# Attention's first unit with k's groups in another order and features times values group by group; a softmax with one maximum for each part of the tokens

### What is the reference?

```python
def phi(x):                                   # attention, 4 batches x 8 heads, 576 tokens, width 64
    proj = x @ w_phi                          # 64 -> 128
    proj = proj - max(abs(proj), axis=-1)
    return concat([exp(proj), exp(-proj)])
kv, z = phi(k).T @ v, phi(k).sum(tokens)
x = (phi(q) @ kv) / (phi(q) @ z + 1e-6)       # x: 2304 x 512

logits = x @ moe_phi                          # 2304 x 32 slots
d = exp(logits - logits.max(0)); d /= d.sum(0) + 1e-9
slot_input = d.T @ x                          # 8 experts x 4 slots x 512
slot_out = relu(slot_input @ w1) @ w2         # per expert
c = exp(logits - logits.max(1)); c /= c.sum(1) + 1e-9
x = c @ slot_out

P = balanced(exp(x @ w_gate - max))           # 8 rounds of rows and columns
out = sum over experts of P[:, e] * (relu(x @ w1[e]) @ w2[e])
```

### What was edited?

In the first unit k's groups are taken in the order 1, 0, 2, with a load for each, and features times values are computed for one group at a time, between the projections of q, into two banks; the fillers there are gone. In the softmax each row of the logits (a band and a slot) is cut at 256 of its 576 tokens; each part has its own maximum, its own exponentials, its own transposes and its own sum of products (banks 2 and 3), and both are brought to the common maximum by two factors at the end. ScalarE's copies of the logits come after the factors. The transposes of the combine weights are spread: two of five groups stay where they were, three come after the experts' second layer.

```diff
+def tiles_of(u, which, g):
+    return (1, 0, 2)[g] if u == which == 0 else g
...
+            sp.dma_start(kT[:, GT * P:2 * GT * P], k[0][:, GT * P:2 * GT * P]).then_inc(first_loaded[0], 16)
+            sp.dma_start(kT[:, :GT * P], k[0][:, :GT * P]).then_inc(first_loaded[1], 16)
+            sp.dma_start(kT[:, 2 * GT * P:], k[0][:, 2 * GT * P:]).then_inc(k_loaded, 16)
...
+        def kv_bank(u, r):
+            return ps[6] if u == 0 and r == 1 else ps[4]
...
+            def kv_group(g):
+                pe.wait_ge(k_feat, g + 1)
+                if g == 0:
+                    pe.wait_ge(v_loaded, 16)
+                for r in range(2):
+                    for c in range(2):
+                        ins = kv_tiles(0, r, c, ((4, 3, 5), (0, 1, 2), (6, 7, 8))[g])
+                    if g == NG - 1:
+                        ins.then_inc(kv_ready, 1)
...
+            for g in range(NG):
+                project(0, 0, g)
+            project(0, 1, 0)
+            kv_group(0)
+            project(0, 1, 1)
+            kv_group(1)
+            project(0, 1, 2)
+            t_shifted(0, 0)
+            kv_group(2)
+            for u in range(1, U):
                 project(u, 0, 0)
+                t_shifted(u - 1, 1)
+                if u > 1:
                     kv(u - 1, 1, 1)
...
-            A(ex_l[:, :S // 2], ps[4][:, :S // 2], ACT.Exp, bias=sm[:, 1:2], accum_out=sm[:, 2:3]).then_inc(d_exp, 1)
-            A(ex_l[:, S // 2:S], ps[5][:, :S // 2], ACT.Exp, bias=sm[:, 1:2], accum_out=sm[:, 3:4])
...
+            A(ex_l[:, :CUT], ps[4][:, :CUT], ACT.Exp, bias=sm[:, 1:2], accum_out=sm[:, 2:3]).then_inc(d_exp, 1)
+            act.wait_ge(cmax_found, 2)
+            A(ex_l[:, CUT:S], ps[5][:, :S - CUT], ACT.Exp, bias=sm[:, 30:31], accum_out=sm[:, 3:4])
+            A(ex_l[:, S:S + LEFT], ps[5][:, BT * P - CUT:S - CUT], ACT.Exp, bias=sm[:, 30:31]).then_inc(d_exp, 1)
...
+            A(sm[:, 24:25], ps[1][:, 0:1], ACT.Exp, bias=sm[:, 25:26])
+            A(sm[:, 31:32], ps[1][:, 0:1], ACT.Exp, bias=sm[:, 26:27]).then_inc(group_scaled, 1)
...
+            act.wait_ge(spart_half, 1)
             act.wait_ge(dsum_inverted, 1)
+            A(spart[:, :], ps[2][:, :], ACT.Copy, scale=sm[:, 27:28]).then_inc(part_scaled, 1)
...
+            dve.wait_ge(spart_ready, 1)
+            dve.wait_ge(part_scaled, 1)
+            V.scalar_tensor_tensor(out=spart[:, :], in0=ps[3][:, :], scalar=sm[:, 32:33], in1=spart[:, :], op0=ALU.mult, op1=ALU.add).then_inc(spart_stored, 1)
...
-            keep_warm(8, ps[3])
+            keep_warm(2, ps[1])
...
+            pe.wait_ge(d_exp, 1)
+            by_token(ex_l, (0, 1)).then_inc(dtok_ready, 1)
             pe.wait_ge(cmax_stored, 1)
             TR(ps[0][0:1, 0:P], sm[:, 0:1], ident[:, :]).then_inc(cmax_row, 1)
-            keep_warm(6, ps[3])
+            keep_warm(4, ps[1])
             pe.wait_ge(d_stored, 1)
+            token_products(0, 2)
+            pe.wait_ge(d_exp, 2)
+            by_token(ex_l, (2, 3, 4)).then_inc(dtok_ready, 1)
+            token_products(1, 2).then_inc(spart_half, 1)
+            pe.wait_ge(cmax_negated, 1)
+            M(ps[1][:, 0:1], rowt[0:1, :], one1[:, :], start=True, stop=True).then_inc(cmax_spread, 1)
             pe.wait_ge(d_stored, 2)
+            token_products(2, 3)
+            pe.wait_ge(group_summed, 1)
+            M(ps[1][:, 8:9], gsel[:, :], sm[:, 28:29], start=True, stop=True).then_inc(dsum_ready, 1)
+            token_products(3, 3)
...
             ins.then_inc(spart_ready, 1)
...
+                    combine_transposed(3)
+                    combine_transposed(4)
+            combine_transposed(0)
+            combine_transposed(1)
             so_transposed(1)
-            keep_warm(2, ps[2])
+            pe.wait_ge(ct_stored, 1)
+            combine_transposed(2)
             pe.wait_ge(st_act, 1)
```

More of the change, by code:

```diff
@@ L37 @@
 LEFT = S - BT * P
+CUT = 2 * P
 PARTS = [range(0, 3), range(3, 6), range(6, 8)]
@@ L44 @@
 FIRST_BANKS = [0, 1, 2, 5, 6, 0, 1, 2]
+COMBINE_BANKS = [2, 3, 0, 6, 1]
 HB = 3
@@ L175, in build @@
         wphi_loaded, routing_loaded = sem("wphi_loaded"), sem("routing_loaded")
-        first_loaded = sem("first_loaded")
+        first_loaded = [sem("first_loaded0"), sem("first_loaded1")]
         q_loaded, k_loaded, v_loaded = sem("q_loaded"), sem("k_loaded"), sem("v_loaded")
@@ L192, in build @@
         dtok_ready, group_scaled, group_summed = sem("dtok_ready"), sem("group_scaled"), sem("group_summed")
+        part_scaled = sem("part_scaled")
         ltok_ready, ltok_shift = sem("ltok_ready"), sem("ltok_shift")
@@ L407, in kv_out @@
                 act.wait_ge(kv_ready, 2 * u + r + 1)
-                A(kv_sb[u % 2][:, r, :, :], ps[4][:, :2 * PVW].rearrange("p (c d) -> p c d", c=2), ACT.Copy).then_inc(kv_stored, 1)
+                A(kv_sb[u % 2][:, r, :, :], kv_bank(u, r)[:, :2 * PVW].rearrange("p (c d) -> p c d", c=2), ACT.Copy).then_inc(kv_stored, 1)
             def q_features(u, g, half):
@@ L419, in k_features @@
                 act.wait_ge(shifted, 2 * NG * u + g + 1)
-                x = kp[:, :, GT * g:GT * (g + 1), 0, :]
-                A(kp[:, :, GT * g:GT * (g + 1), 1, :], x, ACT.Exp, scale=-1.0)
+                t = GT * tiles_of(u, 0, g)
+                x = kp[:, :, t:t + GT, 0, :]
+                A(kp[:, :, t:t + GT, 1, :], x, ACT.Exp, scale=-1.0)
                 A(x, x, ACT.Exp).then_inc(k_feat, 1)
@@ L444, in _ @@
             act.wait_ge(cmax_found, 1)
-            A(ex_l[:, :S // 2], ps[4][:, :S // 2], ACT.Exp, bias=sm[:, 1:2], accum_out=sm[:, 2:3]).then_inc(d_exp, 1)
-            A(ex_l[:, S // 2:S], ps[5][:, :S // 2], ACT.Exp, bias=sm[:, 1:2], accum_out=sm[:, 3:4])
[L447 to L451, removed]
+            A(ex_l[:, :CUT], ps[4][:, :CUT], ACT.Exp, bias=sm[:, 1:2], accum_out=sm[:, 2:3]).then_inc(d_exp, 1)
+            act.wait_ge(cmax_found, 2)
+            A(ex_l[:, CUT:S], ps[5][:, :S - CUT], ACT.Exp, bias=sm[:, 30:31], accum_out=sm[:, 3:4])
+            A(ex_l[:, S:S + LEFT], ps[5][:, BT * P - CUT:S - CUT], ACT.Exp, bias=sm[:, 30:31]).then_inc(d_exp, 1)
             act.wait_ge(cmax_spread, 1)
             act.wait_ge(cmax_stored, 1)
-            A(sm[:, 24:25], ps[1][:, 0:1], ACT.Exp, bias=sm[:, 0:1]).then_inc(group_scaled, 1)
-            act.wait_ge(spart_ready, 1)
+            A(sm[:, 24:25], ps[1][:, 0:1], ACT.Exp, bias=sm[:, 25:26])
+            A(sm[:, 31:32], ps[1][:, 0:1], ACT.Exp, bias=sm[:, 26:27]).then_inc(group_scaled, 1)
+            A(lg[:, :CUT], ps[4][:, :CUT], ACT.Copy)
+            A(lg[:, CUT:S], ps[5][:, :S - CUT], ACT.Copy)
+            A(lg[:, S:S + LEFT], ps[5][:, BT * P - CUT:S - CUT], ACT.Copy).then_inc(lg_act, 1)
+            act.wait_ge(spart_half, 1)
             act.wait_ge(dsum_inverted, 1)
-            A(spart[:, :], ps[2][:, :], ACT.Copy, scale=sm[:, 27:28]).then_inc(spart_stored, 1)
+            A(spart[:, :], ps[2][:, :], ACT.Copy, scale=sm[:, 27:28]).then_inc(part_scaled, 1)
             act.wait_ge(ltok_shift, 1)
@@ L467, in _, with combine_stored @@
                 A(hT[hf][:, 0:4, :], ps[2 * hf][:, :], ACT.Copy).then_inc(ht_act, 1)
-            for j, bank in enumerate((2, 3, 6, 7)):
-                act.wait_ge(ctt_ready, j + 1)
-                A(ct[:, 512 * j:512 * j + 512], ps[bank][:, :], ACT.Copy).then_inc(ct_act, 1)
+            def combine_stored(j, order):
+                act.wait_ge(ctt_ready, order)
+                A(ct[:, 512 * j:512 * j + 512], ps[COMBINE_BANKS[j]][:, :], ACT.Copy).then_inc(ct_act, 1)
+            combine_stored(3, 1)
             act.wait_ge(chunk_used, CHUNKS + 16)
             A(so[0][:, :], ps[4][:, :], ACT.Copy).then_inc(so_act, 1)
+            combine_stored(0, 3)
+            combine_stored(1, 4)
             act.wait_ge(st_ready, 2)
             A(st_view(1), st_psum(1), ACT.Copy).then_inc(st_act, 1)
+            combine_stored(2, 5)
             act.wait_ge(chunk_used, 2 * CHUNKS)
@@ L568, in shift @@
                 src = pj[use % 2][:, :, :GT * P].rearrange("p r (t f) -> p r t f", t=GT)
-                dst = dq[:, (NG * u + g) % 2, :, :, :] if which else kp[:, :, GT * g:GT * (g + 1), 0, :]
+                t = GT * tiles_of(u, which, g)
+                dst = dq[:, (NG * u + g) % 2, :, :, :] if which else kp[:, :, t:t + GT, 0, :]
                 V.tensor_tensor(dst, src, mx[:, use % 2, :, :].unsqueeze(3).broadcast_to([P, 2, GT, P]), ALU.subtract).then_inc(shifted, 1)
@@ L637, in _, with two_tiles @@
             dve.wait_ge(lgp_ready, 1)
-            V.reduce_max(sm[:, 25:26], ps[4][:, :S // 2], AX.X)
+            link(V.reduce_max(sm[:, 25:26], ps[4][:, :CUT], AX.X))
+            V.tensor_scalar(sm[:, 1:2], sm[:, 25:26], -1.0, None, ALU.mult).then_inc(cmax_found, 1)
             dve.wait_ge(lgp_ready, 2)
-            link(V.reduce_max(sm[:, 26:27], ps[5][:, :S // 2], AX.X))
-            V.tensor_scalar(sm[:, 1:2], sm[:, 25:26], sm[:, 26:27], -1.0, ALU.max, ALU.mult).then_inc(cmax_found, 1)
```

(125 more changed lines are left out.)

2 lines of the change are left out of this document (removed).

### What did one profiled run look like?

One profiled execution on the slowest core, in us unless ns is written; L12 is line 12 of the kernel. 1 busy time (PEld: TensorE's weight loads), 2 busy tenths in 40 slices (PEclk: granted clock), 3 DMA queues, 4 the chain that ended last, 5 costly groups with the idle time before them and its releaser, 6 DMA issues.

```text
span 1089.5 us, 18920 instructions
## 1 busy us (share of the span) xinstructions
PE 1078.8 (99%) x7791; PEld 880.8 (81%) x7791; DVE 482.5 (44%) x945; ACT 312.3 (29%) x674; POOL 8.4 (1%) x20
## 2 busy tenths in 40 slices
PE   9999999999999999999999999999999999999998
PEld 8899964576788888888888888888888888888886
DVE  6888843424653443334334432433344333433332
ACT  5566531412122332222213221322222222221210
POOL 1000000100000000000000000000000000000000
PEclk9999999999999999999999999999999999999999
DMA  7676379947340110011001100110011001001111
GB/s 256 232 254 232 108 253 391 382 153 224 109 104 29 30 49 1 1 39 39 1 1 39 39 1 3 39 39 1 1 41 38 1 1 49 11 1 39 39 49 48
DMA packets 35348, 91.64 MB, mean 84 GB/s; under 512 B 5184, under 2 KB 5440, under 8 KB 35264
## 3 DMA queue, kind: packets, MB, share of 16 engines
q1 hardware_dynamic: 35264, 90.42, 24.6%
HBM read 82.02 MB, written 4.72 MB: 80 GB/s over the span
## 4 chain that ended last, share of the span: by engine, by line
PE 97%; DMA 1%; DVE 0%; issue 0%; ACT 0%; SPq 0%; POOL 0%; POOLq 0%
PE ps L1177 24%; PE ps L1176 24%; PE ps L1175 24%; PE pj L1157 6%; PE pj L837 4%; PE ps L868 4%; PE ps L899 3%; DMA w2first<-in_moe_w_dram 1%; PE ps L1110 1%; PE ps L1039 1%; PE ps L852 1%; PE pj L914 1%; PE ps L822 1%; PE ps L1070 0%; PE ps L890 0%; PE ps L926 0%
## 5 line engine op out<-in xcount | busy, mean ns | idle before, releaser
L1177 PE MATMUL ps<-w2hl,hsp 128*128 128x512 f32 x1152 | 452.1, 392 | 0.0
L1176 PE MATMUL ps<-w2hl,hsp 128*128 128x512 f32 x1152 | 450.6, 391 | 0.0
L1175 PE MATMUL ps<-w2hl,hsp 128*128 128x512 f32 x1152 | 449.2, 390 | 0.0
L757 DVE SCALAR_TENSOR_TENSOR hsp<-pj,hsp 128x384 fp32r<-128x384 f32 x382 | 190.8, 551 | 520.5 <-ACT hsp L495 520.4
L495 ACT ACTIVATE hsp<-pj 128x384 fp32r<-128x384 f32 x382 | 162.0, 492 | 647.5 <-PE pj L1157 647.5
L1177 PEld LDWEIGHTS ps<-w2hl,hsp 128*128 128x128 f32 x1152 | 216.2, 188 | 45.9
L1175 PEld LDWEIGHTS ps<-w2hl,hsp 128*128 128x128 f32 x1152 | 216.4, 188 | 43.1 <-DVE hsp L757 0.8
L1176 PEld LDWEIGHTS ps<-w2hl,hsp 128*128 128x128 f32 x1152 | 216.2, 188 | 42.0
L765 DVE SCALAR_TENSOR_TENSOR acc<-ps,p_cur,acc 128x512 f32<-128x512 f32 x126 | 93.5, 742 | 12.8 <-PE ps L1177 12.8
L1157 PE MATMUL pj<-ct,a_cur 128*128 128x384 f32 x288 | 68.2, 338 | 0.0
L1157 PEld LDWEIGHTS pj<-ct,a_cur 128*128 128x128 f32 x288 | 53.2, 187 | 9.4
(11 more groups left out here) (167 smaller groups left out, 498.8 us busy)
## 6 DMA issues: line engine op xcount, KB each, us to landing
wslot<-in_moe_w_dram SPq DMA_DIRECT2D x68, 512.0 KB, 6.5
w1late<-in_moe_w_dram SPq DMA_DIRECT2D x56, 256.0 KB, 5.2
w2raw<-in_moe_w_dram SPq DMA_DIRECT2D x56, 256.0 KB, 2.7
vb<-in_v_dram SPq DMA_DIRECT2D x8, 650.0 KB, 4.0
qT<-in_q_dram SPq DMA_DIRECT2D x8, 576.0 KB, 3.7
out_dram<-acc SPq DMA_DIRECT2D x16, 256.0 KB, 2.0
kT<-in_k_dram SPq DMA_DIRECT2D x7, 576.0 KB, 6.2
a_all<-ast SPq DMA_DIRECT2D x28, 128.0 KB, 2.3
```

Source lines behind the costliest of these rows:

```text
L757: V.scalar_tensor_tensor(out=hsp[par][:, 1, ft, :], in0=hidden_bank(n, ft)[:, :CH], scalar=0.0, in1=hsp[par][:, 0, ft, :].bitcast(FP32), o ...
L1175: M(ps[4 + tt][:, :], hi, w[:, 0, ft, :], start=(ft == 0), stop=False)
L1176: M(ps[4 + tt][:, :], hi, w[:, 1, ft, :], start=False, stop=False)
L1177: ins = M(ps[4 + tt][:, :], lo, w[:, 0, ft, :], start=False, stop=(ft == FT - 1))
```

### What were the times without the change?

| what | value |
|---|---|
| median of 3 runs | 1091.55 us (1090.37 to 1092.38) |
| the profiled execution, its own time | 1091.56 us |
| its span in the trace | 1089.5 us |
| granted TensorE clock, mean | 1.0 of full |
| TensorE busy | 1078.8 us (99% of the span) |
| VectorE busy | 482.5 us (44%) |
| ScalarE busy | 312.3 us (29%) |
| chain that ended last | TensorE 97%, DMA 1%, the rest below 1% each |

### Faster or slower?

New time over old: 1.0020, so close to no change.

The changed kernel takes 1093.26 us in the median of 18 runs (1090.68 to 1097.28); the kernel before took 1091.24 us in 18 runs beside them (1090.37 to 1094.26). The ratio is 1.0020, with a 95% interval of 1.0014 to 1.0026: slower, by about 2 us. The execution in the trace took 1093.01 us, with a span of 1090.8 us against 1089.5.

What follows compares the result with a forecast made beforehand. TensorE's chain with ScalarE close behind bounds the first unit; later the softmax chain and the weights' queue before w2first bind. 1.6 us (softmax, passed on by the queue) + 0.3 (first unit) = 1.9: 1089.6 us, range 1088.0 to 1091.2.

Steps and rivals of the forecast that it cites:

- I give this part 0.1 to 0.3 us.: First unit: features times values mostly leave TensorE's chain, but ScalarE stands close behind, so only 0.1 to 0.3 us gained.
- 17.6 was estimated: First unit: time in us when the first product is complete, inside the last group, for ScalarE to copy; before about 16.4.
- puts it where fillers ran: First unit: most of the 5.1 us of features times values moves out of TensorE's chain to where fillers ran.
- The softmax: 1.6 us.: Softmax: overlapped exponentials let the experts' first layer start at about 164.1 instead of 165.73, 1.6 us gained.
- the 1.8 that were forecast: Softmax: the first part's exponentials overlap the second half, so products by token start about 1.8 us sooner than 157.85.
- 0.2 was put down: Softmax: extra rescaling costs only 0.2 us, since one half is scaled while the other is multiplied.
- so the queue moves by the same 1.6 us: Load of w2first behind queued weights: earlier products and first-layer slot use release the weights, so the queue moves 1.6 us.
- The way to the other side that was named: Late ScalarE copy delays numerators 1.5 us and second rescaling eats the softmax's gain: 1093.0 us; slower by over 0.2%, chance 0.07.

Runs made afterwards that it cites:

- The first unit alone: The changed kernel's first unit (k's groups reordered, features times values by group) with softmax and combine transposes of the kernel before: 1093.44 us, ratio 1.0017.
- The softmax alone: The two-maxima softmax and moved combine transposes, with the first unit and fillers of the kernel before: 1091.20 us, ratio 1.0000.

### Why was the prediction wrong?

It forecast 1089.6 us, 1.9 us faster; measured were 1093.26 us, 2.0 us slower (ratio 1.0020, 1.0014 to 1.0026), outside the stated range of 1088.0 to 1091.2.

**Main cause.** The new first unit has no fillers, and TensorE stands idle between its first projections. Its clock then falls to half (0.50 from 11 to 14 us), just where features times values begin: one group of 48 records takes 3.36 us, the next one, at full clock, 1.55, and the second numerators start 1.48 us late. The first unit alone, with the old softmax, takes 1093.44 us, 1.0017 of before; its three executions with a mean clock of 0.999 took 1090.42 to 1090.66 us, its nine with 0.998 or less 1091.80 to 1094.93. The softmax alone takes 1.0000 of before.

A second cost came with it unseen: TensorE's program became shorter, and the last stage's loop came to stand where TensorE halts after the jump back, a step of 1.28 us in the trace. With eight fillers back between the first projections, and the loop moved to another place by instructions that do nothing, the kernel cannot be told from the one before: ratio 1.0007 (0.9998 to 1.0016), 1092.18 us against 1090.79. How the 2.0 us divide between the two costs is not settled. In the changed kernel the seven executions with a mean clock of 0.999 or more took 1092.80 us in the median, the eleven with 0.998 or less 1094.18: 1.4 us go with the clock (the mean does not say in which stage it fell), and even the seven lie 1.6 us above the kernel before.

**The first unit: "I give this part 0.1 to 0.3 us."** The reason given, that ScalarE's copy of the first product and three times four exponentials hold the numerators where they were, was right: with the clock kept up by fillers the copy starts at 17.59 us (17.6 was estimated) and the numerators at 24.53, against 24.60 before. What failed was the step "puts it where fillers ran": it took the fillers as idle work that can be dropped. They kept TensorE busy while it waited for VectorE; without them it was busy 0.17 us of the stretch from 9 to 10 us, and the clock fell. The Trainium skill, page "TensorE: Matmul & The Clock Gate", section "Part 1: The HAM clock gate", says of the clock that "the default state is throttled, and activity releases the throttle". The trace agrees: 0.50 after the idle stretch, 1.00 before. The idle stretch did not force the fall: with the same eight fillers put a unit later, so that TensorE idled there as long, one execution kept 1.00 and its numerators started at 24.52 us.

**The softmax: 1.6 us.** The direction was right, the size was not. From the logits' last pass to the first products it is now 3.85 us (154.00 to 157.85) instead of 5.55 (152.30 to 157.85), 1.70 us less, close to the 1.8 that were forecast. But from there to the first layer it is 8.69 us instead of 7.88, 0.81 us more where 0.2 was put down. Of that, 0.48 us are the second part's three transposes, which now stand between the first and the second products, and under 0.1 us is the sum of the two halves, which goes through VectorE (0.75 us) after the last product as ScalarE's single copy (0.69 us) did before; the rest is spread over products that no longer run in one piece. The term was 0.9 us, and it was the same 0.9 us in every kernel with the new softmax.

**The weights' queue: "so the queue moves by the same 1.6 us."** When TensorE is early, it moves by less. With the eight fillers back between the first projections the first layer starts 1.5 us earlier than before, and the first of the last stage's weights can be used 0.65 us earlier (203.10 against 203.75). With the same fillers a unit later it is 2.6 us and 1.2 us; with the softmax alone the first layer starts 1.0 us earlier and the last stage's first product 1.9 us later (207.62 against 205.71). A delay can pass on whole: with the loop moved and no fillers, the first layer and that product both start 1.6 us later. In the changed kernel the first layer's 0.81 us were gone by then. The DMA was already busy nearly all of the way there: in 170 to 190 us it moved 408 GB/s before and 396 with the early fillers. What TensorE gains, or is spared by the three groups of combine transposes that moved out of its way (1.3 us), it then mostly waits: for the last weights of the second layer 0.29 us before, 0.66 in the changed kernel, and 1.49 to 2.61 in the five other kernels with the new softmax. And it waits idle: in four of those five traces, the ones whose clock had held in the first unit, the clock falls to 0.50 between 198 and 210 us. In the trace of the kernel with fillers back and loop moved, a lead of 1.2 us at the first layer ends as 0.4 us of span (1089.1 against 1089.5). Where the clock holds, the softmax's gain seems to arrive: of the softmax alone the five executions with a mean clock of 0.999 or more took 1088.90 to 1090.07 us, against 1090.85 before, the six others 1091.20 to 1093.75.

**The way to the other side that was named** (1093.0 us, through a late copy by ScalarE that pushes the numerators back 1.5 us) had the time and the place, but not the mechanism: the copy came late (19.14 us) since TensorE ran at half rate ahead of it. That its 1093.0 us lies so near the measured time is luck: the softmax's gain, which it took as eaten by the rescaling, was there, and the place of the last stage's loop was not thought of at all.

**Open:** why the halt of 1.28 us, taken out, gave only 0.6 us in the median, with an interval of some 2 us around it. The one traced execution of the kernel with the loop moved had its clock at half rate for longer in the first unit (0.50 in all of 10 to 15 us, against 0.66), so the trace cannot settle it. Nor is it known why the kernel without both costs has a median 1.4 us above that of the kernel before while its trace is shorter, why the clock holds in one execution and falls in another, and why the queue moves 396 GB/s instead of 408.

### What carries over to other kernels?

A filler on TensorE is not always free to remove: look at what the granted clock does in the stretch that follows, and put real work into the very gap that the filler held, not behind it. Before counting a gain on an engine, ask whether the stage after it is paced by a transfer: here much of a gain there became a wait, and in four traces the wait was followed by a fall of TensorE's clock. In a kernel with a loop, compare the start of the same instruction in both traces through all of the loop: here a step right after the jump back, with "issue" as the releaser, came and went with the place of the loop in the program, and not with the work that the change had in mind.

### What did the runs show of the hardware that was not expected?

- After the jump back to a loop of 2098 instructions TensorE halts when the loop begins 26 or 10 instructions ahead of a certain place of the program (steps of 1.28, 2.77 and 4.21 us, the last with a clock fall in it), and does not when it begins 14, 21 or 54 behind it (-0.04, -0.06 and none; 0.24 at 7). The halt comes at the same place of the program in three kernels, in one trace of each. The queue of instructions moved 1.06 MB in 65 packets, 16.3 KB each, so the place may be a border between two of them; that is argued from the counts and not shown. The Trainium skill, page "Runtime: NRT & Kernel Launch", section "Instruction fetch mechanics", says that instructions come in blocks of 16 KiB, or 256, and that a taken branch breaks the prefetch; the trace agrees in the size of the packets and in the halt after the jump.
- Whether the clock falls differs from execution to execution of one program. The softmax alone shows what that is worth: its five runs with a mean granted clock of 0.999 or more took 1088.90 to 1090.07 us, its six runs with 0.998 or less 1091.20 to 1093.75. In the changed kernel eleven of 18 runs lie at 0.998 or less, in the kernel before six of the 50 beside the experiments.
- Eight transposes of the identity, placed where TensorE waits anyway, made the kernel 3.3 us slower (1096.53 against 1093.26). In the traces 2.9 us of that are the longer step after the jump back (4.21 against 1.28), where the loop begins 16 instructions later and the clock falls after the halt; with the same eight transposes earlier in the unit, and the loop at the same place, the step was 2.77 us and the kernel took 1093.83.
